# First loads of a recurrent chain put in its order and on two queues, weight loads on ACT's queue, a second buffer and shared inverses

## What was changed

The loads of the first five chunks and the weights' first stores get an explicit order on SyncE. ScalarE's queue issues a of chunks 0 to 2, k and b of chunk 1, and all loads of raw weights (`load_raw`). `winv_kb` has two buffers, each with a semaphore. The last 13 of the 30 substitution steps of the first three inverses (before: of the first) go to VectorE. On VectorE and ScalarE `prepare`, `turn_w` and `widen` have other places in a slot.

```diff
...
-    SHARED = 18
+    SHARED, SPLIT = 18, 3
...
-    winv_kb = sb("winv_kb", [T, BP, HD])
+    winv_kb = sb("winv_kb", [T, 2, BP, HD])
...
-    spread = sem("spread")
+    spread = [sem(f"spread{i}") for i in range(2)]
...
+    def steps_of(x, i, c):
...
+    def load_a(eng, n):
+        upto(eng, pe_at, n - 2)
+        for i in range(B):
+            eng.dma_start(nat_a[quarter(i), n % 3, :, 0:D], steps_of(a, i, n)).then_inc(ld_a[n % 3], 16)
...
+    def load_kb(eng, n):
+        upto(eng, pe_y, n - KEPT + 1)
+        upto(eng, kb_scaled, n - 2)
+        for i in range(B):
+            eng.dma_start(by_head(nat_kb[k_rows(i), n % KEPT, i // 2]), steps_of(k, i, n)).then_inc(ld_kb[n % 3], 16)
+            eng.dma_start(by_head(nat_kb[b_rows(i), n % KEPT, i // 2]), steps_of(b, i, n)).then_inc(ld_kb[n % 3], 16)
...
     def _(sp):
...
-        def load_raw(g):
...
-        def keep(f):
...
-        def load_akb(n):
...
-        for c in SLOTS:
-            n = c + LEAD + 3
-            if c < 0 and real(n):
-                load_akb(n)
-            n = c + LEAD + 1
-            if real(n):
...
-                sp.wait_ge(winv_out, n + 1)
-                upto(sp, kb_scaled, n)
-                for i in range(B):
-                    for rows in (k_rows(i), b_rows(i)):
-                        sp.dma_start(winv_kb[rows, i // 2], winv[quarter(i), n % 2]).then_inc(spread, 16)
-            n = c + LEAD + 4
+        def keep(g):
...
+            for f in (2 * g, 2 * g + 1):
+                sp.wait_ge(prep_lo, f + 1)
+                sp.dma_start(gv_t[f], gv[:, f % 3].bitcast(F32)).then_inc(prep_stored[f % 3], 16)
+                sp.dma_start(wo_t[f], wo[:, f % 3].bitcast(F32)).then_inc(prep_stored[f % 3], 16)
...
+        def load_w(n):
...
-            if c == BEGIN - 1:
-                for n in range(3):
-                    load_gv(n)
-                    load_wo(n)
-            stream(c, 0)
-            n = c + 1
...
+        def spread_winv(n):
+            if real(n):
...
+                sp.wait_ge(winv_out, n + 1)
+                upto(sp, kb_scaled, n - 1)
+                for i in range(B):
+                    for rows in (k_rows(i), b_rows(i)):
+                        sp.dma_start(winv_kb[rows, n % 2, i // 2], winv[quarter(i), n % 2]).then_inc(spread[n % 2], 16)
...
+        def load_r(n):
...
-            n = c + 2
...
+        def load_v(n):
...
+        load_w(0)
+        load_w(1)
+        load_kb(sp, 0)
+        spread_winv(0)
+        load_w(2)
+        spread_winv(1)
+        load_kb(sp, 2)
+        load_w(3)
+        spread_winv(2)
+        load_a(sp, 3)
+        load_kb(sp, 3)
+        spread_winv(3)
+        load_w(4)
+        load_a(sp, 4)
+        load_kb(sp, 4)
+        load_v(0)
+        load_r(0)
+        spread_winv(4)
+        keep(0)
+        load_w(5)
+        load_v(1)
+        load_w(6)
+        keep(1)
+        load_a(sp, 5)
+        load_kb(sp, 5)
+        for c in range(NC + 1):
+            spread_winv(c + LEAD + 1)
+            load_w(c + LEAD + 3)
+            if c == BEGIN - 1:
+                for n in range(3):
+                    load_gv(n)
+                    load_wo(n)
+            stream(c, 0)
+            load_r(c + 1)
+            load_v(c + 2)
...
-            if c > 0 and real(n):
-                load_akb(n)
-            if c == PREP - 2:
-                load_raw(0)
-            if 0 <= c - PREP < NF // 2:
-                for f in range(2 * (c - PREP), 2 * (c - PREP) + 2):
-                    keep(f)
-                if c - PREP + 1 < NF // 2:
-                    load_raw(c - PREP + 1)
+            if real(n):
+                load_a(sp, n)
+                load_kb(sp, n)
+            if c - PREP < NF // 2:
+                keep(c - PREP)
...
-            pool.wait_ge(spread, 16 * 2 * B * (c + 1))
-            g.tensor_tensor(t, t, flat(winv_kb[:]), ALU.mult).then_inc(kb_scaled, 1)
+            loaded(pool, spread, 2 * B, c)
+            g.tensor_tensor(t, t, flat(winv_kb[:, c % 2]), ALU.mult).then_inc(kb_scaled, 1)
...
-                js = list(range(1, SHARED if n == 0 else C - 1))[part * PER:(part + 1) * PER]
+                js = list(range(1, SHARED if n < SPLIT else C - 1))[part * PER:(part + 1) * PER]
+                early = n < SPLIT and part == G - 1
...
+            def solve(js):
+                substitute(g, ws[:, n % 2], tmp, own, steps, js)
...
+            def done():
+                if n < SPLIT:
+                    own(2 * SHARED - 1)
+                    pool.sem_inc(steps, 2 * (C - 1 - SHARED))
+                own(STEPS)
+                pool.sem_inc(solved, 1)
...
+            if inverts and early:
+                solve(js)
+                done()
...
-            if inverts:
-                substitute(g, ws[:, n % 2], tmp, own, steps, js[0:PER // 2])
+            if inverts and not early:
+                solve(js[0:PER // 2])
...
-            if inverts:
-                substitute(g, ws[:, n % 2], tmp, own, steps, js[PER // 2:])
+            if inverts and not early:
+                solve(js[PER // 2:])
...
-                    if n == 0:
-                        own(2 * SHARED - 1)
-                        pool.sem_inc(steps, 2 * (C - 1 - SHARED))
-                    own(STEPS)
-                    pool.sem_inc(solved, 1)
+                    done()
...
+        def load_raw(g):
...
+            upto_all(act, prep_lo, 2 * g)
+            cols = slice(2 * g * T, 2 * (g + 1) * T)
+            for m, x in enumerate((w_gate, w_val)):
+                dst = stage[:, m].rearrange("p (k c) -> p k c", k=KT)
+                act.dma_start(dst[:, 0:2], x[0:2 * T, cols].rearrange("(k p) c -> p k c", p=T)).then_inc(raw_loaded, 16)
+                for rows in (slice(0, REST), slice(T - REST, T)):
+                    act.dma_start(dst[rows, 2], x[2 * T:, cols]).then_inc(raw_loaded, 16)
+            act.dma_start(raw_o, w_out[cols].rearrange("(f p) c -> p f c", p=T)).then_inc(raw_loaded, 16)
...
+        def widen(n):
+            if real(n):
+                act.wait_ge(kb_scaled, n + 1)
+                upto(act, pe_kbt, n)
+                copy(wide_kb[:, :, :, 0:D], nat_kb[:, n % KEPT].rearrange("p i (h e) -> p i h e", e=D)).then_inc(kb_wide, 1)
...
+        load_a(act, 0)
+        load_kb(act, 1)
+        load_a(act, 1)
+        load_raw(0)
+        load_a(act, 2)
...
-            if 0 <= c - PREP < NF // 2:
-                prepare(c - PREP)
...
+            if c < 0:
+                widen(ca + 1)
...
+            if 1 <= c + 1 - PREP < NF // 2:
+                load_raw(c + 1 - PREP)
...
-            n = ca + 1
-            if real(n):
...
+            if c >= 0:
+                widen(ca + 1)
...
+            if 0 <= c + 1 - PREP < NF // 2:
+                prepare(c + 1 - PREP)
...
+        def turn_w(n):
+            if real(n):
+                loaded(dve, ld_w, B, n)
...
-            if 0 <= c - PREP < NF // 2:
-                prepare(c - PREP)
...
+            if c < 0:
+                turn_w(ca + 2)
...
-            n = ca + 2
...
+            if 0 <= c - PREP < NF // 2:
+                prepare(c - PREP)
+            if c >= 0:
+                turn_w(ca + 2)
...
-                if m == 0:
+                if m < SPLIT:
...
-                            dve.wait_ge(late_steps, n - (2 * SHARED - 1))
-                    substitute(vec, ws[:, 0], xt[:, 1], own, late_steps, range(SHARED, C - 1))
+                            dve.wait_ge(late_steps, m * 2 * (C - 1 - SHARED) + n - (2 * SHARED - 1))
+                    upto(dve, pe_u, m * G)
+                    substitute(vec, ws[:, m % 2], xt[:, (m + 1) % 2], own, late_steps, range(SHARED, C - 1))
...
```

More of the change, by code:

```diff
@@ L167, in substitute, with by_head @@
             engine.tensor_tensor(ws[:, j + 1:C, 0:j], ws[:, j + 1:C, 0:j], tmp[:, 0:below, 0:j], ALU.add).then_inc(step, 1)
+    def steps_of(x, i, c):
+        return x[i, :, c * C:(c + 1) * C].rearrange("h t d -> t h d")
+    def by_head(t):
+        return t.rearrange("p (h d) -> p h d", d=D)
+    def load_a(eng, n):
[8 more added lines that the diff above has]
+            eng.dma_start(by_head(nat_kb[b_rows(i), n % KEPT, i // 2]), steps_of(b, i, n)).then_inc(ld_kb[n % 3], 16)
     @block.sync
     def _(sp):
[L171 to L175, removed]
-        def load_raw(g):
[L179 to L186, removed]
-        def keep(f):
-            sp.wait_ge(prep_lo, f + 1)
-            sp.dma_start(gv_t[f], gv[:, f % 3].bitcast(F32)).then_inc(prep_stored[f % 3], 16)
-            sp.dma_start(wo_t[f], wo[:, f % 3].bitcast(F32)).then_inc(prep_stored[f % 3], 16)
         def load_gv(n):
@@ L222, in stream @@
                 load_gv(n + 3)
-        def load_akb(n):
-            upto(sp, pe_at, n - 2)
-            for i in range(B):
[L227 to L232, removed]
-        for c in SLOTS:
-            n = c + LEAD + 3
-            if c < 0 and real(n):
-                load_akb(n)
-            n = c + LEAD + 1
-            if real(n):
```

(33 more changed lines are left out.)

## What the kernel has to compute

```python
def _attn_ref(r, k, v, w, a, b):            # each 4 x 8 x 768 x 40
    for t in range(S):
        y[:, :, t] = np.einsum('bhd,bhde->bhe', rt, state)
        Sa = np.einsum('bhde,bhe->bhd', state, at)
        state_decay = state * wt[:, :, None, :] - np.einsum('bhd,bhe->bhde', Sa, bt)
        state = state_decay + np.einsum('bhd,bhe->bhde', vt, kt)

def _moe_ref(x, w_gate, w_val, w_out):      # x: 3072 x 320, d_ff 1536
    return (1.0 / (1.0 + np.exp(-(x @ w_gate))) * (x @ w_val)) @ w_out

def _moe2_ref(x, w_in, w_out):              # d_ff 2048
    h = x @ w_in
    return (h * (1.0 / (1.0 + np.exp(-1.702 * h)))) @ w_out

x = attn_out.transpose(0, 2, 1, 3).reshape(B * S, H * D)
return _moe2_ref(_moe_ref(x))
```

## The kernel as it stood

| | before |
|---|---|
| median of 3 runs | 1267.35 us (1266.83 to 1268.01) |
| profiled execution, its own time | 1269.51 us |
| its span in the trace | 1267.8 us |
| mean granted TensorE clock | 0.955 of full speed |
| busy: TensorE, VectorE, ScalarE, GpSimd | 1080.7, 563.0, 436.3, 520.4 us |
| chain that ended last: TensorE, SyncE's DMA issues | 71%, 20% of the span |

### Its profile

One profiled execution on the slowest core, in us unless ns is written; L12 is line 12 of the kernel. 1 busy time (PEld: TensorE's weight loads), 2 busy tenths in 40 slices (PEclk: granted clock), 3 DMA queues, 4 the chain that ended last, 5 costly groups with the idle time before them and its releaser, 6 DMA issues.

```text
span 1267.8 us, 39686 instructions
## 1 busy us (share of the span) xinstructions
PE 1080.7 (85%) x17160; PEld 904.2 (71%) x17160; DVE 563.0 (44%) x834; ACT 436.3 (34%) x726; POOL 520.4 (41%) x807
## 2 busy tenths in 40 slices
PE   0322634787999999999999999999999999999998
PEld 0211534675777777777777777777789999999997
DVE  3326544743455554645453442322344343434333
ACT  0322322532444333433343322224333333333332
POOL 2172847566767666676758540007311010101000
PEclk9999766788999999999999999999999999999999
DMA  4465555456656666675564445459420110100000
GB/s 75 97 155 148 143 144 146 116 153 170 156 152 170 162 181 158 160 198 155 147 177 148 121 127 164 135 188 329 164 71 9 38 46 0 46 0 21 0 21 21
DMA packets 213919, 152.49 MB, mean 120 GB/s; under 512 B 167552, under 2 KB 188032, under 8 KB 213760
## 3 DMA queue, kind: packets, MB, share of 16 engines
q1 hardware_dynamic: 213760, 150.16, 43.5%
HBM read 120.98 MB, written 21.23 MB: 112 GB/s over the span
## 4 chain that ended last, share of the span: by engine, by line
PE 71%; SPq 20%; issue 3%; POOL 2%; DVE 2%; DMA 1%; ACT 0%; DVEq 0%; ACTq 0%; POOLq 0%
PE ps L395 6%; PE ps L397 5%; PE ps L396 5%; PE ps L1076 4%; PE ps L1075 4%; PE ps L1074 4%; SPq L245 4%; PE ps L384 4%; PE ps L1094 4%; PE ps L1093 4%; PE ps L1095 3%; PE ps L435 3%; SPq L269 2%; PE ps L436 2%; PE ps L437 2%
## 5 line engine op out<-in xcount | busy, mean ns | idle before, releaser
L167 POOL TENSOR_TENSOR ws<-ws,tmp 128x58 f32<-128x58 f32 (+7 forms) x347 | 202.8, 584 | 27.2
L164 POOL TENSOR_TENSOR tmp<-ws 128x58 f32<-128x58 f32 (+7 forms) x347 | 190.5, 549 | 24.0
L395 PE MATMUL ps<-x_a,gv 128*128 128x512 f32 x288 | 126.0, 438 | 21.8 <-DVE stage L733 15.6
L912 POOL CAST x_a<-x_in 128x1536 f32 (+1 forms) x6 | 8.8, 1466 | 323.2 <-PE ps L1097 190.5
L1156 DVE TENSOR_TENSOR g<-sig,ps 128x512 f32<-128x512 f32 x96 | 66.0, 687 | 134.5 <-ACT sig L1135 134.5
L1076 PE MATMUL ps<-wo_hi,gv 128*128 128x320 f32 x384 | 118.7, 309 | 0.0
L1075 PE MATMUL ps<-wo_lo,gv 128*128 128x320 f32 x384 | 118.5, 309 | 0.0
L1074 PE MATMUL ps<-wo_hi,gv 128*128 128x320 f32 x384 | 118.2, 308 | 0.0
L397 PE MATMUL ps<-x_a,gv 128*128 128x512 f32 x288 | 114.8, 399 | 0.0
L396 PE MATMUL ps<-x_l,gv 128*128 128x512 f32 x288 | 114.5, 398 | 0.0
L1135 ACT ACTIVATE sig<-ps 128x512 f32<-128x512 f32 x96 | 57.5, 599 | 147.5 <-PE ps L1097 147.5
(11 more groups left out here) (128 smaller groups left out, 2371.6 us busy)
## 6 DMA issues: line engine op xcount, KB each, us to landing
gv<-gv_t SPq DMA_DIRECT2D x72, 768.0 KB, 5.6
wo<-wo_t SPq DMA_DIRECT2D x72, 320.0 KB, 3.6
gv_t<-gv SPq DMA_DIRECT2D x12, 768.0 KB, 4.7
winv_kb<-winv SPq DMA_DIRECT2D x192, 40.0 KB, 2.4
nat_w<-w_dram SPq DMA_DIRECT2D x96, 40.0 KB, 2.1
nat_a<-a_dram SPq DMA_DIRECT2D x96, 40.0 KB, 4.2
nat_kb<-k_dram SPq DMA_DIRECT2D x96, 40.0 KB, 2.2
nat_kb<-b_dram SPq DMA_DIRECT2D x96, 40.0 KB, 2.3
```

The lines of the kernel that those rows point to most:

```text
L164: engine.tensor_tensor(tmp[:, 0:below, 0:j], ws[:, j + 1:C, j:j + 1].to_broadcast([T, below, j]), ws[:, j:j + 1, 0:j].to_broadcast([T, bel ...
L167: engine.tensor_tensor(ws[:, j + 1:C, 0:j], ws[:, j + 1:C, 0:j], tmp[:, 0:below, 0:j], ALU.add).then_inc(step, 1)
L395: mm(out, hi[:, cols], x_a[:, at0, m], start=m == 0, stop=False)
```

## Expected

The prediction took SyncE's DMA issuing to bound the kernel until the first reload of split weights; 45 us of issues removed, less 2 us of new waits, gave 1267 - 43 = 1224 us, range 1207 to 1244 us.

## Timing with the edit

Run time went down by 1.7%.

The changed kernel takes 1247.51 us (median of 4 runs, 1246.44 to 1249.16) against 1267.57 us of the kernel before (median of 4): ratio on record 0.983, 95% interval 0.9807 to 0.9854 (the quotient of the two medians is 0.984). It is 20.1 us faster; 43 us were forecast, and the time lies 3.5 us above the range.

What follows compares the result with a forecast made beforehand.

Steps and rivals of the forecast that it cites:

- SyncE's issuing bound the kernel: Until split weights are first reloaded at 257.2 us, SyncE's DMA issuing binds: 74.8% of the chain's first 330 us, 247 us.
- the forecast's strongest rival: Both queues share one issuing rate, so the 45 us return and new SyncE stalls add: 1272 us; chance of slower 0.05.
- what is won early shifts the rest: TensorE is busy 296.6 of 300 us from 400 to 700 us, so gains ahead of 257 us shift the rest unchanged.
- 45 us of issuing taken from SyncE: Ahead of 257 us: raw loads 32 us, a 6.6, k and b 3.9, one load of w about 2 leave SyncE's path.
- SyncE's remaining 212 us still bind: In the preparing part, SyncE's remaining issues still bind, so earlier inverses, second buffer and reordering are given nothing.
- 2 us for new waits: On SyncE, whose fixed order can stall on a reciprocal or prepared block: 2 us set against the 45 us.
- 12 us for the other issues: On SyncE, beside the raw loads: issues of a 6.6 us, k and b 3.9 us, one load of w about 2 us.
- slots of 28 us: In the preparing part, a slot with weight preparation should fall from 34.2 us to some 28 us.

## Review

### Why the prediction was wrong: right cause, a gain forecast at twice its size

The forecast was 1224 us, 43 us less than before; 1247.5 us was measured, 20 us less. The gain comes from the loads of raw weights, which SyncE no longer issues: moved alone to ScalarE's queue, they brought the first reload of split weights, which ends the preparing part, from 256.2 to 235.9 us; the whole change brought it to 233.0 us. By the traces, the gain was halved because SyncE's issues stopped being what everything waits for: up to that reload the chain of waits lay on them for 102 of 233 us, before for 255 of 256, and SyncE itself came to stand still.

**Right: SyncE's issuing bound the kernel, and the raw loads are the main cause of the gain.** With the loads of raw weights alone moved to ScalarE's queue the kernel before takes 0.987 of its time; with them put back on SyncE the changed kernel takes 1.002. The whole change takes 0.983. Had the two queues shared one issuing rate, as the forecast's strongest rival had it, the moved loads would have won nothing. The Trainium skill, "DMA: Bandwidth & Descriptors", section "Issuing engines are not separate DMA queues", says that issuing from several engines saves only the time that issuing takes. The trace agrees: the raw loads alone took SyncE's issuing from 254.9 to 227.4 us. The page also calls that time usually small beside the DMA. Here it was not small in sum: 254.9 of the 256.2 us ahead of the first reload.

**Right: what is won early shifts the rest.** From the first reload to the end it is 1011.6 us before, 1013.9 after, and 1010.7 to 1014.9 in the four kernels of the experiments.

**Right in size, nearly: 45 us of issuing taken from SyncE.** It was 41.4 us (254.9 to 213.5).

**Wrong: "SyncE's remaining 212 us still bind", with 2 us for new waits.** This is the step that failed. SyncE still issued for 213.5 us, as forecast, but these issues bound only in part, and SyncE stood still 18.2 us longer than before, nearly always for VectorE's reciprocal, whose result it spreads. That reciprocal stands at the head of a slot, behind the result of the slot before and, in every second slot, behind 9 to 11 us of a substitution on VectorE; two of these three are the change's. Before, the last five reciprocals ahead of the reload had ended 1.5 to 11.3 us before SyncE came for them; where it comes sooner by more than that, it waits. The prediction noticed the mechanism ("can stall on a reciprocal") and priced it at 2 us without laying VectorE's order beside SyncE's. With the reciprocal moved ahead of the substitution, 14.0 us of standing still went and the first reload came 8.8 us sooner (1240.11 us, ratio 0.9776): that much of the loss is shown by trial. But standing still is not a cost by itself. With only the first inverse shared between GpSimd and VectorE, as before the change, 7.4 us of it went, issuing grew by 7.1 us, and the kernel took 1245.17 us (0.9825), which cannot be told from the changed kernel's time.

**Wrong: 12 us for the other issues, and slots of 28 us.** The forecast let a slot with weight preparation fall from 34.2 to 28 us. It credited 12 us to the issues of a, k, b and w that were moved or put off, and nothing to the new order of loads and the earlier inverses. With the raw loads back on SyncE all these parts together save 19.3 us of issuing and add 21.3 us of waits: no gain. The result of slot 0 does come earlier in the changed kernel (118.4 against 142.6 us), but slots 0 to 3 then take longer, 103.7 us from the result of slot 0 to that of slot 3 against 95.4: 34.6 us a slot, not 28.

**The sum, mended:** 41.4 of issuing, less 18.2 of waits, less 2.3 us after the first reload, is 20.9 us, the difference of the profiled spans (1267.8 and 1246.9). This is how the time divides, and not a price of each term, since issuing grew where waits went.

**Left open:** why issuing grows when waits go (below) was read in the traces and not tried by itself. Nor was it tried to take ScalarE's wait for a store away, which also stands in the chain in the preparing slots (up to 10.4 us before the second half of a weight split). So of the 23 us that were forecast and not won, trial traces 8.8 us, up to the first reload, to the reciprocal's place; the rest is read from the traces alone.

### What to carry to other kernels

When a transfer queue binds, take its issues away and then ask what its next wait is: lay the program order of the engine that feeds the queue beside the queue's own order, and put the small operation that the queue waits for ahead of long work that nobody waits for. Here the sum of the removed issue times was too high a forecast: the last reciprocals had been ready only 1.5 to 11.3 us ahead of the queue, and a queue that comes sooner by more than that waits for them. Read such leads from the trace before, and do not take a queue that is busy for one that binds: look whether the chain of waits still runs through it. Try the parts of a bundled change singly: here the raw loads alone carried most of the gain (0.987, the whole 0.983), and sharing two more inverses bought nothing that could be measured. The second buffer, the new order and the moved loads of a, k and b were tried only together.

### What the runs showed of the hardware that was not expected

The time to issue the same DMAs was not constant: it varied with what had been issued just before. The eight issues that spread `winv` took 4.97 to 5.26 us in the kernel before in the four slots where seven raw loads stood between them and the stores, and 6.90 us in the one slot where they followed the stores at once:

```profile
216.93 4.98 SPq L245 DMA_DIRECT2D winv_kb<-winv  x8
...
245.82 0.45 SPq L192 DMA_DIRECT2D wo_t<-wo  x1
246.37 6.90 SPq L245 DMA_DIRECT2D winv_kb<-winv  x8
...
256.23 0.45 SPq L200 DMA_DIRECT2D gv<-gv_t  x1
```

In the changed kernel they took 6.53 and 7.47 us directly behind the stores and 5.86 and 5.66 us after a wait of 4 us. The stores are not all of it: once, at 69.7 us of the kernel before, they took 5.93 us with no store issued yet.

Part of what the raw loads had taken on SyncE was thus passed to what was issued next. A raw group took 5.6 to 6.3 us on SyncE behind the stores, 5.3 us there ahead of all stores (the first group; 4.2 us where it was put back in the changed kernel), and 4.0 to 5.3 us on ScalarE, once 8.2. With the raw loads moved alone, SyncE's issuing fell by 27.5 us and not by the 34.6 us that they had filled; 6.4 of these 7.1 us stand in the ten spreadings, which took 59.5 us in place of 53.1. That the stores themselves slow the issues behind them is a reading of these traces; no run tried it.
